# ScalarE copies a rotated tile one step later, behind the next tile's copy out of the transpose bank

**Profile.** How to read it: one execution, slowest core, us unless ns; L and a number is a source line. 1 busy time by engine, 2 the same in 40 slices (tenths; PEclk the granted TensorE clock), 3 DMA queues, 4 the chain that set the end, 5 groups by cost and what they waited for, 6 DMA issues and landing times.

```text
span 519.5 us, 8801 instructions
## 1 busy us (share of the span) xinstructions
PE 512.3 (99%) x3338; PEld 467.5 (90%) x3338; DVE 283.7 (55%) x701; ACT 181.8 (35%) x455; POOL 260.8 (50%) x254
## 2 busy tenths in 40 slices
PE   8999999999999999999999999999999998999998
PEld 7788899889988999999889998888888998999997
DVE  7866757648566553222221322255555899995242
ACT  6764344354543521111001320265566323331010
POOL 5793734214413000799999789531345559920000
PEclk9999999999999999999999999999999999999999
DMA  7963044220320004037746615530022566637232
GB/s 214 320 219 91 7 154 159 74 87 23 93 69 1 21 0 122 23 140 274 272 137 245 245 82 213 212 122 1 1 61 68 146 185 168 194 93 217 69 111 91
DMA packets 27851, 65.27 MB, mean 126 GB/s; under 512 B 2848, under 2 KB 12192, under 8 KB 26272
## 3 DMA queue, kind: packets, MB, share of 16 engines
q1 hardware_dynamic: 27664, 64.70, 38.0%
q10 hardware_dynamic: 144, 0.00, 0.0%
HBM read 45.03 MB, written 19.66 MB: 125 GB/s over the span
## 4 chain that ended last, share of the span: by engine, by line
PE 88%; DVE 7%; ACT 2%; issue 1%; POOL 1%; DMA 0%; DVEq 0%; ACTq 0%
PE bank L1086 14%; PE bank L1106 13%; PE bank L1319 13%; PE bank L1337 12%; PE bank L1844 11%; PE bank L1881 7%; PE bank L1616 5%; PE bank L630 4%; PE bank L610 4%; PE bank L583 2%; PE bank L593 1%; DVE apart L1769 1%; DVE apart L1772 1%; PE bank L1016 1%; PE bank L549 1%
## 5 line engine op out<-in xcount | busy, mean ns | idle before, releaser
L1086 PE MATMUL bank<-xnT,w1h 128*128 128x256 f32 x384 | 73.3, 290 | 0.3 <-issue 0.3
L1319 PE MATMUL bank<-xnT,w1h 128*128 128x384 f32 x256 | 65.2, 335 | 0.0
L1086 PEld LDWEIGHTS bank<-xnT,w1h 128*128 128x128 f32 x384 | 59.7, 190 | 2.9 <-issue 1.2
L1086 PE MATMUL bank<-xnT,w1l 128*128 128x256 f32 x192 | 54.2, 282 | 0.0
L1844 PE MATMUL bank<-ring,z_hi 128*128 128x384 f32 x192 | 49.4, 338 | 0.1
L1300 ACT ACTIVATE hTh<-bank 128x384 fp32r<-128x384 f32 x32 | 15.5, 490 | 95.7 <-PE bank L1319 95.7
L533 ACT ACTIVATE sp_buf<-sp_buf,row_max 128x256 f32<-128x256 f32 (+1 forms) x96 | 46.0, 482 | 7.1 <-DVE row_max L474 7.1
L1319 PEld LDWEIGHTS bank<-xnT,w1h 128*128 128x128 f32 x256 | 46.4, 188 | 0.6
L1277 DVE SCALAR_TENSOR_TENSOR hTl<-bank,hTh 128x384 fp32r<-128x384 f32 x32 | 17.7, 557 | 50.7 <-ACT hTh L1300 50.7
L474 DVE CUSTOM_DVE_ANT_0 sp_buf<-bank,bias 128x256 f32<-128x256 f32 (+1 forms) x96 | 32.9, 398 | 18.4 <-PE bank L583 13.3
L1319 PE MATMUL bank<-xnT,w1l 128*128 128x384 f32 x128 | 42.9, 335 | 0.0
(11 more groups left out here) (173 smaller groups left out, 1291.6 us busy)
## 6 DMA issues: line engine op xcount, KB each, us to landing
ring<-tok_parts SPq DMA_DIRECT2D x42, 384.0 KB, 3.5
tok_parts<-tok_mixed SPq DMA_DIRECT2D x6, 1536.0 KB, 5.8
raw<-w SPq DMA_DIRECT2D x7, 1024.0 KB, 5.8
tok_parts<-tok_plain SPq DMA_DIRECT2D x6, 1152.0 KB, 5.2
tok_sb<-wtokT SPq DMA_DIRECT2D x6, 768.0 KB, 6.8
v_sb<-vwin SPq DMA_DIRECT2D x16, 256.0 KB, 2.9
k_sb<-kcols SPq DMA_DIRECT2D x16, 200.0 KB, 4.5
q_sb<-qT SPq DMA_DIRECT2D x24, 128.0 KB, 4.2
```

The costliest lines, as they stand in the source:

```text
L1086: last = nc.tensor.matmul(bank_of(n)[:, 0:AN], wt[q][:, d, f * P:(f + 1) * P], xnT[:, AT * c:AT * c + AT, low, d, :], start=(d, m) == orde ...
L1319: last = nc.tensor.matmul(h_bank[f % 2][:, 0:CN], wt[slot][:, d, fs], tokens(low, d), start=first, stop=(d == DC - 1 and wt is w1l))
```

**Timings so far.**

- median of 3 runs: 522.04 us
- the profiled execution's own time: 521.34 us
- its span: 519.5 us
- TensorE matmul busy: 512.3 us (99%)
- VectorE busy: 283.7 us (55%)
- ScalarE busy: 181.8 us (35%)
- GpSimd busy: 260.8 us (50%)
- granted TensorE clock, all 40 slices: 9 tenths or more
- rotation steps 0 to 12 lie at: about 331 to 404 us of the span

**Task.**

```python
theta = x @ w_theta
zr, zi = x * cos(theta), x * sin(theta)
y = einsum('ts,bsd->btd', w_tok_r, zr) + einsum('ts,bsd->btd', w_tok_i, zi)
u = x + y
out = u + maximum(u @ w_ch, 0)
```

**Patch.** ScalarE's copy of rotated tile m into z_hi (or zi_h) stood at the end of step m+2, behind the sines of tile m+1. It now stands in step m+3, behind the x2Th copy and ahead of the x2T_kept copy of that step. One more step of `rotation_scalar` is run for the last tile. VectorE's and TensorE's programs are unchanged.

```diff
@@ rotation_scalar(act, t)
                 nc.scalar.activation(x2Th[:, t % 2, :, :].rearrange("p c n -> p (c n)"), x2T_bank[:, :],
                                      ACT.Copy).then_inc(x2T_hi, 1)
+            if t >= 3:
+                m = t - 3
+                act.wait_ge(z_ready, m + 1)
+                if m < TILES:
+                    nc.scalar.activation(z_hi[:, m, :, :], trig[:, m % 2, :, :], ACT.Copy).then_inc(z_high, 1)
+                else:
+                    nc.scalar.activation(zi_h[:, m - TILES, :], z_next[:, m - TILES, 1, :],
+                                         ACT.Copy).then_inc(zi_high, 1)
+            if t < TT:
                 if t == 0:
                     act.wait_ge(theta_split, 1)
                 elif t >= AT:
...
-            if 2 <= t < TILES + 2:
-                m = t - 2
-                act.wait_ge(z_ready, m + 1)
-                nc.scalar.activation(z_hi[:, m, :, :], trig[:, m % 2, :, :], ACT.Copy).then_inc(z_high, 1)
-            if TILES <= t - 2 < TT:
-                s = t - 2 - TILES
-                act.wait_ge(z_ready, t - 1)
-                nc.scalar.activation(zi_h[:, s, :], z_next[:, s, 1, :], ACT.Copy).then_inc(zi_high, 1)
@@ mixing_scalar(act)
-            for t in range(TILES + 1, TT + 2):
+            for t in range(TILES + 1, TT + 3):
                 rotation_scalar(act, t)
```

**Forecast.** TensorE was taken to bound nearly the whole rotation, except for stalls where the first mixing product begins. 522.04 us less 0.45 + 0.40 + 0.1 = 0.95 us gave 521.1 us, range 520.7 to 521.9 us.

**After the run.** Run time stayed within half a per cent, down by 0.26%.

| | kernel before | with the change |
|---|---|---|
| median, 13 runs each | 521.86 us | 520.36 us |
| fastest to slowest | 521.22 to 522.54 | 520.14 to 521.27 |
| ratio | | 0.9974, 95% interval 0.9967 to 0.9981 |
| the profiled execution's own time | 521.34 us | 521.27 us |
| its span | 519.5 us | 519.5 us |

The change is 1.50 us faster by the medians.

The account below looks back on a forecast made before the run.

Parts of the forecast that it names:

- The main cause: Rotation, start of first mixing product: z_hi copy, 0.95 us, stands ahead of the x2Th copy that TensorE's theta product waits for.
- The gain term: TensorE's transposes in the rotation: stalls of 0.45 + 0.40 + 0.1 = 0.95 us are won back.
- The third part: Step ahead of the two stalled ones, of somewhat other work: 5.40 us against 5.33, up to 0.1 us more lost.
- The step that failed: Whole kernel: TensorE wins back only its stalls, 0.95 us, the rest of ScalarE's relief is slack; 522.04 gives 521.1 us.
- A step that was wrong without costing anything: ScalarE and VectorE loop between x2Th copies: shrinks from 5.74 to about 4.8 us, below TensorE's 5.33 us.
- The feared way to a slower time: Beside the MLP's matmul groups: moved copy delays z_lo and VectorE's low parts, about 1 us, 523.0 us; slower had chance 0.09.

**Why the prediction missed, and where the 1.5 us came from.**

**The main cause, right in mechanism.** The prediction said that ScalarE's copy of a rotated tile to the matmul type (z_hi, 0.95 us) stood in a loop of ScalarE and VectorE, ahead of x2Th, ScalarE's copy out of the transpose bank, for which TensorE's next theta product waits. It said that TensorE stalled for this only around the start of the first mixing product. The distance from the first to the last transposes of the rotation fell from 67.47 to 66.41 us, and to 66.40 us in a second profile of the same change: 1.06 us, of which 1.02 us in three spacings that went from 5.40, 5.78 and 5.73 us to 5.26, 5.31 and 5.32 us. With every other copy moved and these three (tiles 3 to 5) left, the kernel took 521.92 us against 521.74 us before, and the stalls stayed. With the change and small ScalarE copies of 0.84 us in all at the old place in each of the three loops, it took 521.69 us against 521.70 us. The time that ScalarE spent ahead of x2Th is the cause, whatever it does in it.

**The gain term was sized too small.** The prediction added stalls of 0.45 + 0.40 + 0.1 = 0.95 us. The measured parts are 0.47, 0.41 and 0.14 us, 1.02 us in all, and 1.06 us over the whole rotation. The third part was taken as up to 0.1 us, against 5.33 us of steps with other work, though the trace before has a stall-free step of the same work right ahead of it, of 371.03 - 365.77 = 5.26 us (TensorE timeline before):

```profile
365.77 0.60 PE L1626 MATMUL bank<-ident,x 128*128 128x128 f32 x4
...
371.03 0.60 PE L1626 MATMUL bank<-ident,x 128*128 128x128 f32 x4
```

**The step that failed: 0.95 us as all that can be won back, taken from 522.04 us.** The medians fell by 1.50 us and not by 0.95. The forecast missed by 521.09 - 520.36 = 0.73 us, in three parts. The 522.04 us was the median of three runs, and thirteen runs of that kernel have 521.86 us, 0.18 us less. The stalls were 1.06 us, 0.11 us more. The last 0.44 us lie in neither. The first two parts alone would give 520.80 us, inside the range of 520.7 to 521.9 us; the last put the result outside. The range went 0.4 us below the forecast after three runs within 0.19 us, while runs of that same kernel lie between 521.05 and 522.54 us in all series. When the same pair was timed again, the changed kernel took 520.82 us, which the range would have held.

**Where the other 0.44 us of the 1.50 us came from.** Not from the rotation or behind it, by the traces: the way from the last transposes to P5, the next mixing product that waits for VectorE, is 34.39 us before and 34.40 us after. In the pair timed again, the gain was 0.92 us (ratio 0.9979, interval 0.9970 to 0.9988), and 1.06 us, a ratio of 0.9980, is inside that interval and inside the one of the 1.50 us (0.9967 to 0.9981). The fastest runs differ by 1.08 us (521.22 and 520.14) and, in the pair timed again, by 0.92 us.

The profiled executions show a source of such a difference. TensorE's first matmul of the MLP starts at 24.05 to 24.12 us in four of the eight profiles and at 24.57 to 24.96 us in the other four, in code that no kernel changed. From there to the first transposes all eight take 306.8 to 307.2 us, so the offset is carried along. The trace before had 24.06 us and the trace after 24.96 us, which is why their spans are equal although the rotation is 1.06 us shorter. The times of these two executions less this start are 497.28 and 496.31 us, 0.97 us apart.

The late start goes back to a transfer. GpSimd begins to split the MLP's weights when they land, and the later that is, the longer the last product of this split (w1l) runs beside VectorE's normalization (xn), whose result TensorE transposes ahead of that first matmul. Lines of GpSimd, VectorE and TensorE, before and then after:

```profile
14.40 0.62 POOL L314 TENSOR_SCALAR w1h<-raw 128x512 fp32r<-128x512 f32 x1 [2.70 <-DMA raw<-w]
...
20.94 1.27 POOL L317 TENSOR_TENSOR w1l<-raw,w1h 128x512 fp32r<-128x512 f32 x1
21.62 1.26 DVE L1001 TENSOR_SCALAR xn<-x,mean_var 128x512 f32<-128x512 f32 x2
```

```profile
15.76 0.62 POOL L314 TENSOR_SCALAR w1h<-raw 128x512 fp32r<-128x512 f32 x1 [4.05 <-DMA raw<-w]
...
22.30 1.32 POOL L317 TENSOR_TENSOR w1l<-raw,w1h 128x512 fp32r<-128x512 f32 x1
21.65 2.25 DVE L1001 TENSOR_SCALAR xn<-x,mean_var 128x512 f32<-128x512 f32 x2
23.96 0.66 PE L1024 MATMUL bank<-ident,xn 128*128 128x128 f32 x4 [0.65 <-DVE xn L1001]
```

The four profiles with the early start have this split begin at 13.44 to 14.40 us and xn take 0.88 to 1.26 us; the four with the late start have 15.03 to 15.76 us and 1.88 to 2.25 us. No run varied the landing by itself.

That the surplus of 0.44 us is another draw of these starts is the likeliest reading. In the runs with the gain of 1.50 us, 8 of 13 of the changed kernel lie within 0.3 us of its fastest, and 3 of 13 of the kernel before. In the pair timed again it is 1 of 11, and 7 of 33. The median of the changed kernel thus fell into the group next to its fastest the first time, and not the second. Only the profiled executions show their start, so this part is argued and not shown.

**A step that was wrong without costing anything.** The prediction took the loop of ScalarE and VectorE, from one x2Th copy to the next, to shrink from 5.74 to about 4.8 us, below TensorE's 5.33 us. It shrank to 5.43 and then 5.56 us (x2Th at 377.88, 383.31 and 388.87), still longer than TensorE's 5.31 us. Without the copy at its end, the next step begins sooner, so VectorE's z_lo (the low part of the rotated tile) now starts before GpSimd is done with its product of x with the sines and cosines, and hardly advances until GpSimd has ended. Timelines of VectorE and GpSimd, before (z_lo starts 0.04 us behind GpSimd's end, 379.69) and after (0.75 us ahead of it, 380.46):

```profile
377.14 2.55 POOL L1507 TENSOR_TENSOR trig<-x,trig 128x512 f32<-128x512 f32 x2 [3.20 <-ACT trig L1563]
...
379.73 1.22 DVE L1598 TENSOR_TENSOR z_lo<-trig,z_hi 128x1024 fp32r<-128x1024 f32 x1
```

```profile
377.92 2.54 POOL L1507 TENSOR_TENSOR trig<-x,trig 128x512 f32<-128x512 f32 x2 [3.02 <-ACT trig L1572]
...
379.71 1.83 DVE L1599 TENSOR_TENSOR z_lo<-trig,z_hi 128x1024 fp32r<-128x1024 f32 x1
383.48 2.55 POOL L1507 TENSOR_TENSOR z_next<-x,trig 128x512 f32<-128x512 f32 x2 [3.02 <-ACT trig L1572]
385.12 1.99 DVE L1599 TENSOR_TENSOR z_lo<-trig,z_hi 128x1024 fp32r<-128x1024 f32 x1
```

Slack kept this from costing time, which the prediction had not reckoned with. x2Th follows the start of the transposes by 0.64, 0.76 and 1.00 us in steps 7, 8 and 9 (ScalarE timeline after, against the transposes at 377.24, 382.55 and 387.87):

```profile
377.88 0.60 ACT L1545 ACTIVATE x2Th<-bank 128x512 fp32r<-128x512 f32 x1
...
383.31 0.57 ACT L1545 ACTIVATE x2Th<-bank 128x512 fp32r<-128x512 f32 x1
...
388.87 0.57 ACT L1545 ACTIVATE x2Th<-bank 128x512 fp32r<-128x512 f32 x1
```

The loop falls 0.12 and 0.24 us further behind in two steps, and then come the tiles with the shorter split, before TensorE notices. With the copies of tiles 3 to 5 alone moved, the step behind them held one more ScalarE copy, of 0.52 us, and TensorE lost half a microsecond again (a spacing of 5.82 us).

**The feared way to a slower time**, 523.0 us, was that the copy, nearer to z_lo and ahead of ScalarE's kept copy of the transposes, would hold up VectorE's low parts of the MLP. It did not: the spacings of the transposes beside the MLP are within 0.02 us of before up to step 6.

**What to carry to other kernels.**

Look for short stalls in the spacing of a repeated instruction, not in busy time, and compare a stage with a stall-free repeat of the same work in the same trace. When a copy is taken out of a loop of several engines, redo the loop with the new starts: what moves forward can run into an engine that it used to follow. For a change of a fraction of a per cent, three runs of the kernel before say little about its spread, and a profiled span is compared stage by stage, since another start can cancel the whole gain.

**What the runs showed of the hardware.**

VectorE's subtraction of two SBUF tiles hardly advances while GpSimd multiplies two others. Over these executions z_lo (128x1024) takes 1.22 us when GpSimd is idle, and 1.42, 1.47, 1.53, 1.83 and 1.99 us when it starts 0.33, 0.39, 0.45, 0.75 and 0.91 us before GpSimd's end: each time the overlap plus 1.08 us, so 0.14 us of it pass beside GpSimd. With an overlap of 0.06 to 0.07 us it stays at 1.22 us. GpSimd's pair, started first, stays at 2.54 to 2.56 us. With the product ended earlier, z_lo of tile 4 fell from 1.83 to 1.22 us. The Trainium skill, SBUF — State Buffer, section Who interferes with whom, says that a VectorE instruction with two SBUF inputs contends with a GpSimd instruction that reads SBUF. The numbers here agree.

Small ScalarE copies issue closely: five of 25 columns take 0.57 us and eight of 16 columns 0.84 us to the start of the next, 0.11 us each, where 0.2 us had been estimated from the larger ones.
